# Gated linear attention on one core: gates stored with leading zeros, the range test on ScalarE in two passes, and a dense state

### Which function is being tuned?

```python
def _attn_ref(q, k, v, alpha):            # B=4, H=8, S=768, D=48; alpha = 0.8 + 0.2 * rand
    state = np.zeros((B, H, D, D))
    for t in range(S):
        state = alpha[:, :, t, :, None] * state + np.einsum('bhd,bhe->bhde', k[:, :, t], v[:, :, t])
        y[:, :, t] = np.einsum('bhd,bhde->bhe', q[:, :, t], state)
    return y
...
x = attn_out.transpose(0, 2, 1, 3).reshape(B * S, H * D)
x = _moe_ref(x=x, **moe_kwargs)           # E=8, hidden 1024
return _moe2_ref(x=x, **moe2_kwargs)      # E=4, hidden 1024, all experts weighted
```

### Which lines change?

The host lays the gates out twice more: `gated` has 513 columns for each partition, with zero in the first column of each pair and in the last column, and `first` holds the first gate of each chunk and pair for all steps. The scans read the loaded gates, where they read the clamped copy, so both clamps go. The range test moves to ScalarE: it takes `relu(gate - 1.25)` and `relu(0.7 - gate)` of the loaded gates, each with a sum, and GpSimd's two subtractions go. The decayed state is kept as 64 columns for each pair, where it stood in 128 columns with zeros off the diagonal; its decay and its update are one instruction each on 128 partitions, where they were two on 64. TensorE applies it as 8 matmuls of 64x64, where there were 4 of 128x128. The next load also waits for the range test, and the loop that issues the loads is unrolled.

```diff
@@ sync
-                sp.dma_start(inp[b][:, 2 * W:3 * W], qka[b, c, :, 2 * W:3 * W]).then_inc(gates_loaded[b], 16)
+                sp.dma_start(inp[b][:, 2 * W:3 * W + 1], gated[b, c]).then_inc(gates_loaded[b], 16)
...
             load(0, 0)
+            sp.dma_start(gate0[:, :, :], first).then_inc(first_loaded, 16)
...
-            with sp.Fori(0, CHUNKS - 1) as c:
+            for c in range(CHUNKS - 1):
                 for b in range(B):
                     sp.wait_ge(delta_ready, c * B + (b + 1))
+                    sp.wait_ge(gates_checked, c * B + (b + 2))
                     load(b, c + 1)
@@ gpsimd
-                pool.memset(dstate[b][:, :, :], 0.0).then_inc(consts, 1)
...
-                if least >= 1:
-                    pool.wait_ge(excess_used, n)
-                given, kept = pairs(inp[b][:, 2 * W:3 * W]), pairs(gates[b % 2][:, 0:W])
-                pool.tensor_tensor(pairs(excess[:, :])[:, :, 1:P], given[:, :, 1:P], kept[:, :, 1:P], ALU.subtract)
-                pool.tensor_tensor(pairs(excess[:, :])[:, :, 0:1], given[:, :, 0:1], gate0[b % 2][:, :, :],
-                                   ALU.subtract).then_inc(excess_ready, 1)
@@ tensor
-                if least >= 1:
-                    pe.wait_ge(yt_copied, n)
-                for a in range(PAIRS):
-                    pe.matmul(p_yt[:, a * P:(a + 1) * P], dstate[b][:, a, :], inp[b][:, a * P:(a + 1) * P],
+                for h in range(H):
+                    a, g = h // 2, h % 2
+                    r = slice(g * HR, (g + 1) * HR)
+                    pe.matmul(p_yt[r, a * P:(a + 1) * P], dstate[b][r, a, :], inp[b][r, a * P:(a + 1) * P],
                               start=(a == 0), stop=False, skip_group_check=True)
@@ scalar
-                act.activation(cut[:, :], excess[:, :], ACT.Square, accum_out=excess2[:, bass.ds(m, 1)]
-                               ).then_inc(excess_used, 1)
+            def check_gates(m, b, c, least):
+                act.wait_ge(gates_loaded[b], c * 16 + 16)
+                if least >= 1:
+                    act.wait_ge(gates_checked, m if least == 1 else m + 1)
+                given, waste = pairs(inp[b][:, 2 * W:3 * W])[:, :, 1:P], pairs(cut[:, :])[:, :, 1:P]
+                act.activation(waste, given, ACT.Relu, bias=gate_max[:, 0:1], accum_out=above[:, bass.ds(m, 1)])
+                act.activation(pairs(cut2[:, :])[:, :, 1:P], given, ACT.Relu, bias=gate_min[:, 0:1], scale=-1.0,
+                               accum_out=under[:, bass.ds(m, 1)]).then_inc(gates_checked, 1)
@@ vector, decay
                 dve.wait_ge(gates_loaded[b], c * 16 + 16)
                 if least >= 2:
                     dve.wait_ge(oper_ready, m - 1)
-                    dve.wait_ge(excess_ready, m - 1)
-                given, kept = pairs(inp[b][:, 2 * W:3 * W]), pairs(gates[j][:, 0:W])
-                dve.tensor_scalar(kept[:, :, 1:P], given[:, :, 1:P], GATE_MIN, GATE_MAX, ALU.max,
-                                  ALU.min).then_inc(dve_order, own.one())
-                dve.tensor_scalar(gate0[j][:, :, :], given[:, :, 0:1], GATE_MIN, GATE_MAX, ALU.max,
-                                  ALU.min).then_inc(dve_order, own.one())
-                dve.wait_ge(dve_order, own.now())
-                after = gates[j][:, 1:W + 1]
+                if least == 0:
+                    dve.wait_ge(first_loaded, 16)
+                    dve.wait_ge(dve_order, own.now())
+                here, after = inp[b][:, 2 * W:3 * W], inp[b][:, 2 * W + 1:3 * W + 1]
                 dve.tensor_tensor_scan(suf[j][:, ::-1], after[:, ::-1], ends[:, ::-1], 0.0,
                                        ALU.mult, ALU.add).then_inc(dve_order, own.one())
...
-                for g in range(2):
-                    r = slice(g * HR, (g + 1) * HR)
-                    last = dve.tensor_tensor(dstate[b][r, :, g * HR:(g + 1) * HR], state[b][r, :, :],
-                                             total[r, :, :].to_broadcast([HR, PAIRS, HR]), ALU.mult)
-                last.then_inc(decay_ready, 1)
+                dve.tensor_tensor(dstate[b][:, :, :], state[b][:, :, :],
+                                  total[:, :, :].to_broadcast([P, PAIRS, HR]), ALU.mult).then_inc(decay_ready, 1)
@@ vector, update
-                for g in range(2):
-                    r = slice(g * HR, (g + 1) * HR)
-                    last = dve.tensor_tensor(state[b][r, :, :],
-                                             p_delta[r, 0:PAIRS * HR].rearrange("p (a d) -> p a d", d=HR),
-                                             dstate[b][r, :, g * HR:(g + 1) * HR], ALU.add)
-                last.then_inc(delta_used, 1)
+                dve.tensor_tensor(state[b][:, :, :], p_delta[:, 0:PAIRS * HR].rearrange("p (a d) -> p a d", d=HR),
+                                  dstate[b][:, :, :], ALU.add).then_inc(delta_used, 1)
```

More of the change, by code:

```diff
@@ L55, with build @@
 SUB = BLK // P
-def build(nc, qka, v, emb_t, emb, tau, w1a, w2a, probs, w1b, w2b, out):
+def build(nc, qka, gated, first, v, emb_t, emb, tau, w1a, w2a, probs, w1b, w2b, out):
     ctx = ExitStack()
@@ L86, in build @@
         early = ExitStack()
-        inputs = sb(early, "inputs", [P, B, 3 * W])
+        inputs = sb(early, "inputs", [P, B, 3 * W + 4])
         inp = [inputs[:, b, :] for b in range(B)]
@@ L91, in build @@
         suf = [sb(early, f"suf{j}", [P, W]) for j in range(2)]
-        gate0 = [sb(early, f"gate0{j}", [P, PAIRS, 1]) for j in range(2)]
+        gate0 = sb(early, "gate0", [P, STEPS, PAIRS])
         total = sb(early, "total", [P, PAIRS, 1])
-        gates = [sb(early, f"gates{j}", [P, W + 1]) for j in range(2)]
-        excess = sb(early, "excess", [P, W])
         starts = sb(early, "starts", [P, W])
@@ L102, in build @@
         state = [sb(early, f"state{b}", [P, PAIRS, HR]) for b in range(B)]
-        dstate = [sb(early, f"dstate{b}", [P, PAIRS, P]) for b in range(B)]
+        dstate = [sb(early, f"dstate{b}", [P, PAIRS, HR]) for b in range(B)]
         x_sb = [sb(early, f"x_sb{j}", [P, MODEL]) for j in range(2)]
@@ L110, in build @@
         cut = sb(early, "cut", [P, W])
-        excess2 = sb(early, "excess2", [P, STEPS])
+        cut2 = sb(early, "cut2", [P, W])
+        above = sb(early, "above", [P, STEPS + 1])
+        under = sb(early, "under", [P, STEPS + 1])
+        gate_max = sb(early, "gate_max", [P, 1])
+        gate_min = sb(early, "gate_min", [P, 1])
         tau_sb = sb(early, "tau_sb", [P, 1])
@@ L208, in build @@
         decay_ready = sem("decay_ready")
-        excess_ready = sem("excess_ready")
-        excess_used = sem("excess_used")
+        first_loaded = sem("first_loaded")
+        bounds_set = sem("bounds_set")
+        gates_checked = sem("gates_checked")
         oper_ready = sem("oper_ready")
@@ L285, in build @@
         out_stored = sem("out_stored")
-        CONSTS = 13
+        CONSTS = 10
         BANKS = 4
@@ L801, in copy_kst @@
                 act.copy(kst[least % 2][:, :], p_kst[:, :]).then_inc(kst_copied, 1)
-            def measure_excess(m, least):
-                act.wait_ge(excess_ready, m + 1)
+            def check_gates(m, b, c, least):
+                act.wait_ge(gates_loaded[b], c * 16 + 16)
                 if least >= 1:
-                    act.wait_ge(excess_used, m)
-                act.activation(cut[:, :], excess[:, :], ACT.Square, accum_out=excess2[:, bass.ds(m, 1)]
-                               ).then_inc(excess_used, 1)
+                    act.wait_ge(gates_checked, m if least == 1 else m + 1)
[3 more added lines that the diff above has]
+                               accum_out=under[:, bass.ds(m, 1)]).then_inc(gates_checked, 1)
             def copy_yt(m, least):
@@ L828, in copy_x @@
                                ).then_inc(squared, 1)
-            measure_excess(0, 0)
+            act.wait_ge(bounds_set, 2)
+            check_gates(0, 0, 0, 0)
             copy_kst(0, 0)
-            measure_excess(1, 1)
+            check_gates(1, 1, 0, 1)
             for g in range(2):
@@ L836, in _ @@
             last.then_inc(turn_made, 1)
+            act.wait_ge(first_loaded, 16)
+            act.wait_ge(gates_checked, 2)
+            every = gate0[:, :, :].rearrange("p n a -> p (n a)")
+            act.activation(cut[:, 0:STEPS * PAIRS], every, ACT.Relu, bias=gate_max[:, 0:1],
+                           accum_out=above[:, STEPS:STEPS + 1])
+            act.activation(cut2[:, 0:STEPS * PAIRS], every, ACT.Relu, bias=gate_min[:, 0:1], scale=-1.0,
+                           accum_out=under[:, STEPS:STEPS + 1]).then_inc(gates_checked, 1)
             act.wait_ge(emb_loaded, 16)
@@ L856, in step @@
                 if least < STEPS - 2:
-                    measure_excess(n + 2, least + 2)
+                    check_gates(n + 2, (b + 2) % B, c + (b + 2) // B, least + 2)
             def w1_high(part=slice(0, KT)):
@@ L1030, in w2_low @@
                 dve.sem_inc(w2_split, 1)
-            for j in range(2):
-                dve.memset(gates[j][:, :], 0.0)
```

(26 more changed lines are left out.)

### What does the profiler show before the change?

How to read it: one execution, slowest core, us unless ns; L and a number is a source line. 1 busy time by engine, 2 the same in 40 slices (tenths; PEclk the granted TensorE clock), 3 DMA queues, 4 the chain that set the end, 5 groups by cost and what they waited for, 6 DMA issues and landing times.

```text
span 1329.8 us, 20261 instructions
## 1 busy us (share of the span) xinstructions
PE 1220.4 (92%) x7165; PEld 1095.4 (82%) x7166; DVE 571.8 (43%) x925; ACT 379.0 (28%) x713; POOL 193.8 (15%) x235
## 2 busy tenths in 40 slices
PE   4877763999999978999999999998999999999998
PEld 3766652899999977999999999997999999999997
DVE  9999997343434333233224224223323323323322
ACT  3333432354445442122122112112212212212211
POOL 6555453122222220000000000000000000000000
PEclk9999986999999998999999999998999999999999
DMA  8544413145244524101101101101101101300000
GB/s 302 182 161 161 172 56 120 36 133 184 88 139 132 185 81 156 59 24 51 46 1 48 47 0 47 48 0 49 48 1 48 48 0 48 118 0 0 20 22 29
DMA packets 50813, 102.73 MB, mean 77 GB/s; under 512 B 7040, under 2 KB 32640, under 8 KB 50640
## 3 DMA queue, kind: packets, MB, share of 16 engines
q1 hardware_dynamic: 42160, 84.22, 18.7%
q0 software_dynamic: 3520, 10.82, 2.5%
q10 hardware_dynamic: 5088, 7.08, 1.5%
HBM read 87.36 MB, written 14.75 MB: 77 GB/s over the span
## 4 chain that ended last, share of the span: by engine, by line
PE 81%; DVE 13%; issue 4%; DMA 1%; ACT 0%; DVEq 0%; ACTq 0%; POOL 0%; POOLq 0%
PE bank L767 10%; PE bank L768 10%; PE bank L769 10%; PE bank L782 10%; PE bank L783 10%; PE bank L784 10%; PE bank L676 3%; PE bank L678 3%; PE bank L688 3%; PE bank L690 3%; PE bank L689 3%; PE bank L677 3%; DVE suf L1057 2%; DVE gate L1052 2%; PE bank L699 2%
## 5 line engine op out<-in xcount | busy, mean ns | idle before, releaser
L990 ACT ACTIVATE act_hi<-bank 128x512 fp32r<-128x512 f32 x192 | 115.0, 599 | 586.8 <-PE bank L769 586.8
L782 PE MATMUL bank<-w_hi,act_hi 128*128 128x384 f32 x768 | 258.5, 337 | 0.0
L784 PE MATMUL bank<-w_hi,act_lo 128*128 128x384 f32 x768 | 258.1, 336 | 0.0
L783 PE MATMUL bank<-w_lo,act_hi 128*128 128x384 f32 x768 | 258.1, 336 | 0.0
L767 PE MATMUL bank<-xt_hi,w_hi 128*128 128x512 f32 x576 | 229.7, 399 | 2.6 <-DVE xt_lo L1423 2.6
L768 PE MATMUL bank<-xt_lo,w_hi 128*128 128x512 f32 x576 | 229.2, 398 | 0.0
L769 PE MATMUL bank<-xt_hi,w_lo 128*128 128x512 f32 x576 | 229.1, 398 | 0.0
L1450 DVE SCALAR_TENSOR_TENSOR act_lo<-bank,act_hi 128x512 fp32r<-128x512 f32 x192 | 132.4, 689 | 163.7 <-ACT act_hi L990 163.7
L782 PEld LDWEIGHTS bank<-w_hi,act_hi 128*128 128x128 f32 x768 | 144.4, 188 | 1.1
L783 PEld LDWEIGHTS bank<-w_lo,act_hi 128*128 128x128 f32 x768 | 144.4, 188 | 0.9
L784 PEld LDWEIGHTS bank<-w_hi,act_lo 128*128 128x128 f32 x768 | 144.4, 188 | 0.0
(11 more groups left out here) (186 smaller groups left out, 1458.1 us busy)
## 6 DMA issues: line engine op xcount, KB each, us to landing
inputs<-qka SPq DMA_DIRECT2D x24, 512.0 KB, 3.8
w_raw<-w1a SPq DMA_DIRECT2D x8, 1536.0 KB, 7.2
w_raw<-w2a SPq DMA_DIRECT2D x8, 1536.0 KB
w_raw<-w1b SPq DMA_DIRECT2D x8, 1536.0 KB, 6.3
w_raw<-w2b SPq DMA_DIRECT2D x8, 1536.0 KB
inputs<-qka SPq DMA_DIRECT2D x24, 256.0 KB, 2.7
vin<-v SPq DMA_DIRECT2D x24, 256.0 KB, 3.9
x_rows<-x_sb ACTq DMA_DIRECT2D x24, 192.0 KB, 1.9
```

What stands on the lines that cost most here:

```text
L782: pe.matmul(o, act_hi[:, f, r], w2_hi[:, f, :], start=(f == 0), stop=False)
L783: pe.matmul(o, act_hi[:, f, r], w2_lo[:, f, :], start=False, stop=False)
L784: last = pe.matmul(o, act_lo[:, f, r], w2_hi[:, f, :], start=False, stop=(f == FT - 1))
L990: act.activation(act_hi[:, f, :], d_h[f % BANKS][:, :], ACT.Relu).then_inc(dh_hi, 1)
```

### How long did it take before?

| what | before |
|---|---|
| times of 3 runs, us | 1334.2, 1329.25, 1333.67 (median 1333.67) |
| span of the profiled execution, us | 1329.8 |
| busy over the span: PE / DVE / ACT / POOL, us | 1220.4 / 571.8 / 379.0 / 193.8 |
| attention | about the first 200 us |
| DVE busy, 60 to 90 us | 29.23 of 30 |
| PE busy, 60 to 90 us | 21.97 of 30 |
| ACT busy, 60 to 90 us | 11.12 of 30 |
| POOL busy, 60 to 90 us | 16.25 of 30 |
| PE's granted clock, 60 to 90 us | 1.00 |

### What was predicted before the run?

The prediction took VectorE's decay alternating with GpSimd's two multiplications as the bound: a step from 7.5 to about 5.75 us, 37 us over 21 steps plus 2 at the start, 1333.7 - 39 = 1295 us, range 1285 to 1308.

### What happened to the run time?

The edit saved 3.3% of the run time.

The changed kernel takes 1288.76 us (median of 4 runs, 1288.01 to 1291.89), the kernel before 1333.49 us (median of 4). The ratio is 0.9674 with a 95% interval of 0.9663 to 0.9686, so 44.7 us are gone, 3.3%. The profiled execution spans 1286.3 us.

What follows compares the result with a forecast made beforehand.

Steps and rivals of the forecast that it cites:

- VectorE's own work (4.9 us after the change): VectorE's step without both clamps, half the decay and half the update: 7.5 - 1.83 - 0.83 = 4.9 us, not expected to be reached.
- alternate with GpSimd's two multiplications: In each step, scan and GpSimd exclude each other, so decay and two multiplications of 1.28 us take turns: 5.7 us.
- 1.83 us a step for the clamps: VectorE's time from 100.95 to the scan at 102.78, which goes when both clamps leave VectorE.
- 0.42 for the half decay: Half of the decay on VectorE goes in each step: 0.83 / 2 = 0.42 us.
- The sum itself: Step time from scan's start to GpSimd's start, 3.57 us less 0.42, plus 2 x 1.28 us of multiplications: 5.7 us.
- a margin: The step was forecast at about 5.75 us, where the alternating work summed to 5.7 us.
- 21 steps at the new pace: 21 steps with a decay, each going from 7.5 to about 5.75 us, give 37 us.
- 2 us for the start: The start of the kernel gives 2 us more, held down by the wait for the first gates.
- 8 matmuls of 64x64 cost what 4 of 128x128 did: On TensorE, the 64x64 matmuls should cost what the 128x128 ones did, as the two halves run side by side.
- the forecast's way to a slower kernel: 64x64 matmuls don't overlap, TensorE's clock halves, its 5.5 us become over 8 a step: about 1345 us; slower: 0.02.
- The 5.5 us that it read as TensorE's need of a step: TensorE needs 21.92 / 4 = 5.5 us of a step, just under the 5.7 us of decay and multiplications.
- The second pass on ScalarE: ScalarE's second pass adds about 0.8 us a step, by estimate, to an engine with room.

### Why was the prediction right?

The prediction was right in direction and size: 1295 us was forecast, 1285 to 1308 us as range, 1288.8 us measured.

**What bounds a step.** It said that VectorE's own work (4.9 us after the change) would not be the bound, and that the decay on VectorE (two scans and the product with the state) would alternate with GpSimd's two multiplications. That is the main cause, and it holds. VectorE's scans and products of two SBUF tiles, and its clamps from SBUF to SBUF, hardly get on while GpSimd multiplies or subtracts; in the profile they look busy. The change took such work away on both engines, and a step fell from 7.51 to 5.58 us, which over 19 steps is 36.6 of the 44.7 us. Three runs show that this and not VectorE's load counts. Splitting the update of the state (one input in PSUM, made beside GpSimd) again into two instructions added 0.43 us of VectorE work a step and left the kernel at 1287.9 us. Splitting the decay's product with the state added the same 0.43 us of work, lengthened a step by 0.43 us and made the kernel 1299.5 us. One more GpSimd multiplication, on tiles that nobody else uses, lengthened a step by 0.52 us and made it 1300.0 us. The Trainium skill says so in "SBUF — State Buffer", section "Who interferes with whom": a VectorE instruction with two SBUF inputs contends with GpSimd instructions that read SBUF, one with at most one SBUF input outside the 2-port modes does not. The traces agree: the mask, with one input in PSUM, takes 0.64 us beside GpSimd, and the scan 2.12 instead of 1.22. The clamps read one SBUF tile and are held up all the same; by that rule they would be in a 2-port mode, which no trace here shows.

**Which part of the change brought what.** The prediction took 1.83 us a step for the clamps and 0.42 for the half decay off VectorE's time, and gave part of it back as a wait of the scan for GpSimd. With the dense state alone (clamps and subtractions still there) a step took 7.12 us, so that part is 0.4 us of the 1.93. The remaining 1.54 us are the clamps and the subtractions. With the clamps alone put back a step rose by 0.53 us; with one GpSimd multiplication alone added it rose by 0.52; with clamps and subtractions both present it rose by 1.54, more than the two together. With both there, the clamp of 4 columns takes 1.22 us because it ends with the subtraction (0.16 without one), and GpSimd's next step starts 3.04 us behind the end of the subtractions, so these add their whole 1.58 us to the chain. How much of the excess of 0.49 us is this meeting is not shown: the multiplication that was added takes 1.04 us undisturbed and is shorter than the subtractions, and these were not put back alone. The merged update brought nothing to a step.

**The size of the step.** 5.75 us was forecast and 5.58 measured. The sum itself gave 5.7: 3.15 us from the scan's start to GpSimd's start, where 3.06 were measured from the end of GpSimd's work to its next start, and 2.56 us of multiplications where 2.52 were; a margin came on top. So a step gained 1.93 us where 1.75 were forecast.

**The number of steps and the start.** It counted 21 steps at the new pace and 2 us for the start. In the traces 19 steps run at that pace, and up to the first of them the kernel gained 4.5 us. That the steps' total came out so close is partly luck, since two errors cancel (21 x 1.75 = 37 us forecast, 19 x 1.93 = 36.6 measured). The miss of 6.2 us is elsewhere: 2.5 us at the start, 0.9 between the steps and the end of routing, and 2.7 behind it. The start was held down as the prediction said, by the load of the first gates: VectorE's first scan began at 6.45 us, before at 5.41. But that was not all. By the third pair of masks (VectorE's work on the scores, one pair a step) the kernel was 6.5 us ahead, and 2.0 of them went again when VectorE waited 4.30 us for ScalarE, which had preparation and range tests ahead of its first copies. That a faster VectorE would run into ScalarE's preparation was not in the forecast.

**TensorE and ScalarE.** That 8 matmuls of 64x64 cost what 4 of 128x128 did was right: the group takes 1.09 us a step and took 1.08. The granted clock stayed at 1.00 (2.4 GHz) from 60 to 150 us, so the forecast's way to a slower kernel, a halved clock with matmuls that don't overlap, did not occur. The 5.5 us that it read as TensorE's need of a step were too many: with GpSimd's product for q left out, a step took 5.02 us, with TensorE busy for 29.95 of 30 us. The second pass on ScalarE was estimated at 0.8 us; each pass takes 0.70 us and 0.18 for its sum, and ScalarE went from 11.12 to 18.75 us of 30 without holding up a steady step.

**Left open.** The last 2.7 us of the difference of the medians (44.7 less the 42.0 gained up to the end of routing) have no cause in the change that a trace shows. The experts, which it does not touch, took 1088.4 to 1091.6 us in seven profiles of kernels that send the same rows to them. The stretch from the last steady step to the end of routing took 55.2 to 57.6 us in the same profiles, the longest at the lowest mean granted clock (0.61 against 0.69). So 2.7 us behind the routing and 0.9 ahead of its end may be scatter; the runs don't settle it.

### What carries over to other kernels?

When VectorE is busy for 97% of a stretch, look for instructions whose record is far longer than the same shape elsewhere (here 1.22 us for a clamp of 4 columns that takes 0.16 alone, and 2.12 for a scan that takes 1.22) and see whether they end with a GpSimd instruction or one undisturbed length behind it. Then the two engines share one budget, and work is to be taken off either, or made to read from PSUM or go to ScalarE. Price a saving by where it stands: work that runs beside GpSimd was worth nothing (the update), work between the end of GpSimd's multiplications and the hand-over of the next step to it counted in full (the decay). After such a gain look at the start of the loop too, where an engine that had time to prepare now has none.

### What did the runs show of the hardware?

The exclusion is looser than start to end. A GpSimd multiplication of 128x512 added to every step takes 1.04 us undisturbed and cost VectorE only 0.52 us a step: it was issued while a scan ran and ended 0.83 us behind it, and the gaps and a reciprocal passed beside it. The Trainium skill, "SBUF — State Buffer", section "SBUF: two separate sides", says that the pair of ports is held "for the whole instruction". By the records, about 0.2 us of this GpSimd instruction lie outside it, and about 0.15 us of a waiting scan (it ends 1.07 us behind GpSimd's end and takes 1.22 alone); whether that is set-up or the way records are kept, no run here shows. Two queues that contend take turns: the waiting scan went in between two GpSimd instructions that stood back to back. And VectorE's reciprocal of 4 columns, with one SBUF input, passed at 0.18 us while GpSimd ran, where the product of 4 columns behind it, with two, took 0.69 us instead of 0.17.
